# Setup order, spread maxima for a third tile, and a gate loaded by tile in a fused mLSTM, MoE and SoLU kernel

## What was changed

The input gate's row is loaded from ScalarE's queue beside the forget gate's. The copies of the turned gates go to VectorE, and TensorE spreads the ends of the chunks before the maxima of tile 0; the step to the running maximum of each row (`m_row`) comes earlier. TensorE spreads the maxima of tile 2 too, in the bank halves that are free by then, and the term that blocks the future is added with 16-bit operands. The output gate is loaded tile by tile into four buffers; ScalarE makes exp(-x) and VectorE adds 1 and takes the reciprocal. Three `w2` loads stand in the tiles and five behind them, and the `w1` loads of blocks 2 to 5 stand in the queue ahead of `w_out` and `w_in`.

```diff
-EARLY = 2
+EARLY = 3
 ...
-        gate_o = place("gate_o", [P, NT, DM])
+        gate_o = place("gate_o", [P, U, DM])
 ...
-        over = place("over", [P, P])
+        over = place("over", [P, P], BF16)
+        ident16 = place("ident16", [P, P], BF16)
 ...
+        spread_banks = ((ps_b[:, 0], ps_l), (ps_t[:], ps_r), (ps_b[:, 0], ps_l))
 ...
-            for k, row in enumerate((f_row, i_row)):
-                sp.dma_start(row[:], gates[k].rearrange("r (c s) -> c r s", c=NCH)).then_inc(gates_in, 16)
+            sp.dma_start(f_row[:], gates[0].rearrange("r (c s) -> c r s", c=NCH)).then_inc(gates_in, 16)
 ...
+            def load_og(t, u):
+                sp.dma_start(gate_o[:, u], og[:, t]).then_inc(og_in[u], 16)
 ...
                 load(u, u)
+                load_og(u, u)
 ...
                 store(t - U, t % U)
-                if t == U:
+                load_og(t, t % U)
+                if t == U + 1:
                     fold(w1_now[:, 0], w1[0], w1_in[0])
-                elif t % 2:
-                    load_w2((t - U) // 2)
+                elif t in (6, 8, 10):
+                    load_w2(t // 2 - 3)
 ...
-            for ex in range(U, E):
+            for ex in range(3, E):
                 load_w2(ex)
             sp.wait_ge(table_ready, 2)
             load_w1(1, 1)
+            for b in range(2, 6):
+                sp.wait_ge(b_hidden, 2 * (b - 1) + R)
+                load_w1(b, b % 2)
             for u in range(U):
                 sp.wait_ge(x_out[u], 16 * (NT // U))
             sp.dma_start(wout_sb[:], w_out.rearrange("(k p) n -> p k n", p=P)).then_inc(wout_in, 16)
             fold(win_sb, w_in, win_in)
-            with sp.Fori(0, (NBLK - 3) // 2) as i:
+            with sp.Fori(0, (NBLK - 7) // 2) as i:
                 for u in range(2):
-                    sp.wait_ge(b_hidden, 2 * (i * 2 + 1 + u) + R)
-                    load_w1(i * 2 + 2 + u, u)
+                    sp.wait_ge(b_hidden, 2 * (i * 2 + 5 + u) + R)
+                    load_w1(i * 2 + 6 + u, u)
 ...
             weigh_keys(1)
-            mask(2)
             for t in range(1, NT):
                 open_gate(t - 1)
                 if 2 <= t + 1 < NT - 2:
                     fade(t + 1)
                     weigh_keys(t + 1)
-                if t + 2 < NT:
+                if EARLY <= t + 2 < NT:
 ...
-            act.dma_start(gate_o[:, 0:U], og[:, 0:U]).then_inc(og_in[0], 16)
+            act.dma_start(i_row[:], gates[1].rearrange("r (c s) -> c r s", c=NCH)).then_inc(gates_in, 16)
+            act.preload_act_table_set("natural_log_exp_and_others")
 ...
-            act.wait_ge(og_in[0], 16)
-            act.activation(gate_o[:, 0:U], gate_o[:, 0:U], ACT.Sigmoid).then_inc(sigmoids, 1)
-            act.preload_act_table_set("natural_log_exp_and_others")
-            act.wait_ge(gates_turned, 1)
-            act.copy(abT[:].rearrange("p k r -> p (k r)"), ps_r[:, 0:2 * ROWS]).then_inc(turned_copied, 1)
-            act.wait_ge(turned_copied, 1)
+
+            def exp_gate(t):
+
+                act.wait_ge(og_in[t % U], 16 * (t // U + 1))
+                act.activation(gate_o[:, t % U], gate_o[:, t % U], ACT.Exp, scale=-1.0).then_inc(gate_e, 1)
 ...
             def grow(t):
 
-                if t < EARLY:
-                    act.wait_ge(spread_done, t + 1)
-                    near, far = ((ps_b[:, 0], ps_l), (ps_y, ps_t))[t]
-                else:
+                if t >= EARLY:
                     act.wait_ge(masked, t - EARLY + 1)
+                if t >= 2:
                     act.wait_ge(prob_ready, 2 * (t - 1))
                 for h in range(H):
                     if t < EARLY:
-                        m = (near, far)[h // 4][:, (h % 4) * P:(h % 4 + 1) * P]
+                        if h % 4 == 0:
+                            act.wait_ge(spread_done, 2 * t + h // 4 + 1)
+                        m = spread_banks[t][h // 4][:, (h % 4) * P:(h % 4 + 1) * P]
 ...
+            exp_gate(0)
+            act.wait_ge(turned_copied, 1)
             grow(0)
             act.wait_ge(factor_args, 3)
             act.activation(factors[:], factors[:], ACT.Exp).then_inc(factors_ready, 1)
             grow(1)
-            act.dma_start(gate_o[:, U:NT], og[:, U:NT]).then_inc(og_in[1], 16)
+            exp_gate(1)
+            grow(2)
             act.dma_start(noise_sb[:], noise).then_inc(rest_in, 16)
             act.dma_start(g_sb[:], g_ln).then_inc(rest_in, 16)
-            grow(2)
             for t in range(1, NT):
                 copy_xT(t - 1)
                 if t + 2 < NT:
                     grow(t + 2)
-                if t == 2:
-                    act.wait_ge(og_in[1], 16)
-                    act.activation(gate_o[:, U:NT], gate_o[:, U:NT], ACT.Sigmoid).then_inc(sigmoids, 1)
-                    act.preload_act_table_set("natural_log_exp_and_others")
+                if t + 1 < NT:
+                    exp_gate(t + 1)
 ...
+            dve.wait_ge(gates_turned, 1)
+            dve.tensor_copy(abT[:].rearrange("p k r -> p (k r)"), ps_r[:, 0:2 * ROWS]).then_inc(turned_copied, 1)
 ...
+            step(dve.tensor_tensor(by_chain(end_b[:]), seg_m[:, :, 1:NCH + 1], carry[:, :, 0:NCH], ALU.max))
             dve.wait_ge(starts_ready, 1)
-            step(dve.tensor_tensor(by_chain(end_b[:]), seg_m[:, :, 1:NCH + 1], carry[:, :, 0:NCH], ALU.max))
-            dve.wait_ge(turned_copied, 1)
-            dve.wait_ge(loc_copied, 1)
             dve.tensor_tensor(factors[:, 0], abT[:, 0], end_b[:], ALU.subtract).then_inc(factor_args, 1)
             dve.tensor_tensor(factors[:, 2], start_b[:], end_b[:], ALU.subtract).then_inc(factor_args, 1)
-            step(dve.tensor_tensor(mT[:], locT[:], start_b[:], ALU.max))
-            dve.tensor_tensor(factors[:, 1], start_b[:], mT[:], ALU.subtract).then_inc(factor_args, 1)
             dve.wait_ge(starts_turned, 1)
             step(dve.tensor_copy(start_c[0:ROWS], ps_r[0:ROWS, 5 * ROWS:5 * ROWS + 1]))
             dve.tensor_scalar(m_row[:], loc_row[:], start_c[0:ROWS], None, ALU.max).then_inc(m_ready, 1)
+            step(dve.tensor_tensor(mT[:], locT[:], start_b[:], ALU.max))
+            dve.tensor_tensor(factors[:, 1], start_b[:], mT[:], ALU.subtract).then_inc(factor_args, 1)
 ...
+                dve.wait_ge(gate_e, t + 1)
+                step(dve.tensor_scalar(gate_o[:, t % U], gate_o[:, t % U], 1.0, None, ALU.add))
+                step(dve.reciprocal(gate_o[:, t % U], gate_o[:, t % U]))
 ...
-            def spread_m(t):
-                banks = ((ps_b[:, 0], ps_l), (ps_y[:], ps_t[:]))[t]
-                for to in banks:
-                    pe.matmul(to, ident[:], over[:].unsqueeze(1).broadcast_to([P, 4, P]), start=True, stop=False,
+            def block_future(t):
+                for to in spread_banks[t]:
+                    pe.matmul(to, ident16[:], over[:].unsqueeze(1).broadcast_to([P, 4, P]), start=True, stop=False,
                               skip_group_check=True)
+
+            def spread_m(t, row):
                 for h in range(H):
                     r = t * H + h
-                    last = pe.matmul(banks[h // 4][:, (h % 4) * P:(h % 4 + 1) * P],
-                                     ident[0:ROWS, r:r + 1].broadcast_to([ROWS, P]), loc_row[:], start=False, stop=True,
+                    last = pe.matmul(spread_banks[t][h // 4][:, (h % 4) * P:(h % 4 + 1) * P],
+                                     ident[0:ROWS, r:r + 1].broadcast_to([ROWS, P]), row[:], start=False, stop=True,
                                      skip_group_check=True)
-                last.then_inc(spread_done, 1)
-
-            pe.wait_ge(over_ready, 2)
-            spread_m(0)
+                    if h % 4 == 3:
+                        last.then_inc(spread_done, 1)
+
+            pe.wait_ge(over_ready, 4)
+            block_future(0)
 
             last_row = ident[:, P - 1:P].broadcast_to([P, P])
-            pe.wait_ge(turned_copied, 1)
-            pe.wait_ge(loc_copied, 1)
+            pe.wait_ge(turned_copied, 2)
             pe.matmul(ps_r[:, 3 * ROWS:4 * ROWS], last_row, locT[:], start=True, stop=True)
             pe.matmul(ps_r[:, 4 * ROWS:5 * ROWS], last_row, abT[:, 1], start=True, stop=True).then_inc(ends_spread, 1)
-            spread_m(1)
+            spread_m(0, loc_row)
 ...
+            pe.wait_ge(starts_ready, 1)
+            pe.matmul(ps_r[0:ROWS, 5 * ROWS:5 * ROWS + 1], start_b[0:1], ones[0:1, 0:1], start=True, stop=True
+                      ).then_inc(starts_turned, 1)
 ...
                 if t >= 1:
                     pe.wait_ge(y_ready, t)
-                else:
-                    pe.wait_ge(decay_ready, 2)
 ...
                 if t == 0:
-                    pe.wait_ge(starts_ready, 1)
-                    pe.matmul(ps_r[0:ROWS, 5 * ROWS:5 * ROWS + 1], start_b[0:1], ones[0:1, 0:1], start=True, stop=True
-                              ).then_inc(starts_turned, 1)
+                    pe.wait_ge(m_ready, 1)
+                    block_future(1)
```

(30 more changed lines are left out.)

## The computation

```python
for t in range(S):                                   # recurrence, per batch and head
    m_new = np.maximum(f_gate[:, :, t] + m, i_gate[:, :, t])
    f_stab = np.exp(f_gate[:, :, t] + m - m_new)
    i_stab = np.exp(i_gate[:, :, t] - m_new)
    C = f_stab * C + i_stab * einsum('bhd,bhe->bhde', vt, kt)
    n = f_stab * n + i_stab * kt
    denom = np.maximum(np.abs(n @ qt), 1.0)
    y[:, :, t] = 1.0 / (1.0 + np.exp(-o_gate[:, :, t])) * (C @ qt) / denom
# experts: the two with the highest noisy logits
out[mask] += top2_w[mask, k, None] * (np.maximum(x[mask] @ w1[e], 0.0) @ w2[e])
# last layer
h = x @ w_in; solu = h * softmax(h)
return (layernorm(solu) * g_ln) @ w_out
```

## Where the time went without the edit

| | before |
|---|---|
| median of 3 runs | 557.49 us (552.84 to 558.45) |
| profiled execution, time | 561.92 us |
| profiled execution, span | 560.2 us |
| TensorE (PE) busy | 521.4 us, 93% |
| VectorE (DVE) busy | 175.5 us, 31% |
| ScalarE (ACT) busy | 134.1 us, 24% |
| GpSimd (POOL) busy | 103.3 us, 18% |
| granted TensorE clock, 10 to 20 us, 20 to 30, 30 to 35 | 1.00, 0.66, 0.65 |
| the same, 35 to 45, 45 to 50, 50 to 55, 55 to 80 | 1.00, 0.71, 0.61, 1.00 |
| the same, 120 to 150, 150 to 400 | 0.89, 1.00 |
| product of the first expert layer (PE L1123), 31 blocks | 121.1 us |
| wait for `w1` of a block (PE L1119) | 2.8 us, once |

### Profiler output for the unedited kernel

The page is one execution under the profiler, slowest core; times in us unless marked ns, Lnnn a source line. Parts: engine busy times, 40 slices in busy tenths (PEclk is TensorE's granted clock), DMA queues, the critical chain, the costliest instruction groups (busy, mean ns, idle before and its releaser), DMA issues.

```text
span 560.2 us, 9912 instructions
## 1 busy us (share of the span) xinstructions
PE 521.4 (93%) x3477; PEld 409.0 (73%) x3478; DVE 175.5 (31%) x453; ACT 134.1 (24%) x285; POOL 103.3 (18%) x133
## 2 busy tenths in 40 slices
PE   8499997288999999999999999999998899999996
PEld 7498996276878788888888887878776465565654
DVE  3344664820010101010101010101103767666653
ACT  4265451001111111111112121212111223333232
POOL 2254850220010101010101010100004212213000
PEclk9887998588999999999999999999999999999999
DMA  7799982998354554546463636364302111211000
GB/s 206 252 332 297 302 289 66 346 293 246 117 185 166 170 181 152 199 142 209 126 225 122 227 121 221 129 210 141 106 25 83 42 42 47 59 35 51 31 25 24
DMA packets 40352, 87.38 MB, mean 156 GB/s; under 512 B 4748, under 2 KB 21292, under 8 KB 40204
## 3 DMA queue, kind: packets, MB, share of 16 engines
q1 hardware_dynamic: 32284, 70.99, 38.8%
q0 software_dynamic: 2640, 9.01, 5.0%
q10 hardware_dynamic: 5408, 7.12, 4.1%
HBM read 78.05 MB, written 9.06 MB: 156 GB/s over the span
## 4 chain that ended last, share of the span: by engine, by line
PE 73%; DMA 3%; DVE 2%; issue 1%; POOL 1%; ACT 0%; SPq 0%; POOLq 0%; ACTq 0%; DVEq 0%
PE ps_y L1136 23%; PE ps_a L1123 21%; PE ps_y L1180 9%; PE ps_a L1119 6%; PE ps_a L1171 4%; PE ps_lr L1171 3%; PE ps_t L1100 2%; DMA w_now<-w 2%; PE ps_b L1189 2%; PE ps_a L1168 1%; PE ps_lr L1168 1%; PE ps_lr L950 1%; DMA yab<-y_dram,slot_idx 1%; DVE stats L870 0%; DVE u_sb L878 0%
## 5 line engine op out<-in xcount | busy, mean ns | idle before, releaser
L1136 PE MATMUL ps_y<-w_sb,hiddenT 128*128 x496 | 138.7, 433 | 0.6 <-ACT y_sb L592 0.6
L1123 PE MATMUL ps_a<-xT,w_now 128*128 128x128 f32 x992 | 121.1, 281 | 0.0
L1123 PEld LDWEIGHTS ps_a<-xT,w_now 128*128 128x128 f32 x992 | 115.2, 195 | 3.9 <-issue 0.2
L1136 PEld LDWEIGHTS ps_y<-w_sb,hiddenT 128*128 128x128 f32 x496 | 91.8, 190 | 35.4 <-issue 1.1
L850 DVE COPY xT<-ps_t 64x128 f32<-64x128 f32 x86 | 24.3, 282 | 260.7 <-PE ps_t L1100 260.1
L475 POOL DMA_INDIRECT xg<-x_dram,token_idx x31 | 29.5, 952 | 245.0 <-PE ps_t L1100 242.1
L584 ACT ACTIVATE hiddenT<-ps_a 128x512 f32<-128x512 f32 x62 | 37.0, 597 | 139.7 <-PE ps_a L1123 139.7
L1180 PE MATMUL ps_y<-wout_sb,hT 128*128 128x320 f32 x192 | 53.9, 434 | 1.9 <-DVE hT L907 1.9
L1180 PEld LDWEIGHTS ps_y<-wout_sb,hT 128*128 128x128 f32 x192 | 35.6, 190 | 16.1 <-DVE hT L907 2.4
L1119 PEld LDWEIGHTS ps_a<-xT,w_now 64*128 64x128 f32 x496 | 30.9, 192 | 18.4 <-issue 16.9
L592 ACT COPY y_sb<-ps_y 128x320 f32<-128x320 f32 x31 | 13.2, 425 | 126.8 <-PE ps_y L1136 126.8
(11 more groups left out here) (191 smaller groups left out, 470.5 us busy)
## 6 DMA issues: line engine op xcount, KB each, us to landing
w_now<-w SPq DMA_DIRECT2D x31, 1024.0 KB, 4.9
w_sb<-w SPq DMA_DIRECT2D x8, 1280.0 KB, 9.8
w_now<-w SPq DMA_DIRECT2D x62, 128.0 KB, 5.4
mb_sb<-m_dram SPq DMA_DIRECT2D x10, 512.0 KB, 7.3
y_dram<-y_sb ACTq DMA_DIRECT2D x31, 160.0 KB, 2.3
kvo_sb<-kvo SPq DMA_DIRECT2D x12, 324.0 KB
qk_sb<-qk SPq DMA_DIRECT2D x24, 160.0 KB
x_dram<-x_sb SPq DMA_DIRECT2D x12, 160.0 KB, 5.6
```

The costliest lines, as they stand in the source:

```text
L1123: last = pe.matmul(ps_a[:, f // 4, (f % 4) * P:(f % 4 + 1) * P], w1_now[:, u, k * F + f * P:k * F + (f + 1) * P], xT[:, k], start=False, s ...
L1136: last = pe.matmul(ps_y[:, 0:DM], hiddenT[:, u, k], w.rearrange("p o n -> p (o n)"), start=(k == 0), stop=(k == FT - 1))
```

## Forecast, written ahead of the run

It took TensorE as the limit of the first 122 us, with VectorE setting the changed tiles at about 6.4 us. About 5 us saved there and 5.5 at block 2: 557.5 - 5 - 5.5 = 547 us, range 540 to 555.

## Timing with the edit

Slower: a run takes 1.7% more time than it did.

| | before | after |
|---|---|---|
| median, first runs | 557.85 us (4 runs) | 566.95 us (4 runs) |
| ratio of these, 95% interval | | 1.0172 [1.0137, 1.0207] |
| median, a later set, all runs | 558.19 us (19 runs) | 562.51 us (12 runs) |
| median, the same set, without the slow runs | 558.10 us (18 runs) | 560.52 us (8 runs) |
| ratio of these, 95% interval | | 1.0042 [1.0010, 1.0074] |

The kernel became slower, by 0.4 to 1.7%, where 547 us was forecast. Runs more than 1.5% above the fastest of their kernel in a set count as slow and are left out of the ratio. The two sets differ by more than their intervals, so the sign is sure and the size is not.

The account below looks back on a forecast made before the run.

Parts of the forecast that it names:

- twelve longer tiles: In the tiles: twelve times 0.85 us, some 10 us, given back because VectorE sets the tile.
- the stop of the sigmoid: On ScalarE in the tiles: the stop and its slow stretch removed, 1.3 + 3.1 us saved.
- the wait for the first gated tile: TensorE's 6.30 us wait for gated tile 0, behind a mask loaded from memory, is removed.
- its slow stretch: After the wait for gated tile 0: the stretch at lower clock goes, about 3 us saved.
- 4 of setup: Before the tiles: earlier spreading of the chunk ends removes some 4 us of setup.
- 5.5 at block 2: Experts, block 2: the 2.8 us wait and the slow product behind it go, saving 5 to 6 us.
- 2.6 for spreading: On TensorE: the added spreading costs about 2.6 us.
- The tile that VectorE sets: In the tiles: reciprocal 2.2 us, with addition and gaps 2.6, makes the tile VectorE's at about 6.4 us.
- The rival in the forecast: TensorE, idle 0.85 us per tile, stays at lower clock; ten tiles take 8.7 us: about 570 us; slower by over 1%: 0.08.
- hides behind routing: After the tiles: one more expert load there was claimed to hide behind routing.

Follow-up runs that it names:

- the addition of two tiles: Kernel after with the first w1 and four w2 loads moved behind the tiles' last loads, 1 added as a broadcast column of ones: 560.23 us.
- setup and spreading alone: Kernel after with Sigmoid as before and the w1 loads of blocks 2 to 5 in their old place: 555.68 us, ratio 0.9961.

## Review

### Why the prediction was wrong

The forecast was 547 us; the kernel took 566.95 us, 1.7% more than before, and in a later set 560.5, 0.4% more. The main cause is the output gate's work on VectorE, 12 reciprocals and 12 additions: put alone on the kernel before it costs 2.56% (573.1 against 558.1 us, so 15.0 us where the forecast's terms make it 5.8: 10.2 for twelve longer tiles less 4.4 for the stop of the sigmoid), and taken off the kernel after it leaves 555.7 us with the old Sigmoid. The second cause is that the rest of the change gained 2.6 us (555.7 against 558.3) where the forecast's terms leave about 16: 6.3 for the wait for the first gated tile and 3 for its slow stretch, 4 of setup, 5.5 at block 2, less 2.6 for spreading.

**The tile that VectorE sets: the step that failed.** The forecast had seen that the reciprocal is dear and that a tile becomes VectorE's, at 6.4 us. (Its 1.7 us of idle time is a mean of ten tiles and would make it 6.2; a steady tile of before has 1.50, and with that 6.4 comes out.) The reciprocal was right: 2.2 us estimated, 2.15 measured, 25.8 us in all. The addition in front of it was put in at about 0.3 us, with the gaps. It takes 0.32 us alone, but up to 2.37 us when GpSimd is busy, because it starts in the middle of GpSimd's chain of the same tile (fade, key weights, mask, a table) and ends only with it: 12.8 us for twelve in the profile after, 16.6 us where no late transfer breaks GpSimd's chain. The tile became 8.3 us, seen in the distance of VectorE's `prob` operations in the profile after (55.00, 63.30, 71.61, 79.92): 1.9 us more than forecast in three tiles, and 1.2 and 1.0 us more in two earlier ones. The tile follows the addition: 6.38 us with an addition of 0.45, 7.6 with one of 1.66 (the addition of two tiles), 8.3 with 2.37, each time 5.9 us beside it. The Trainium skill says on the page SBUF — State Buffer, section Who interferes with whom, that a VectorE instruction in a two-port mode and a GpSimd instruction exclude each other for the whole instruction, and that one with two inputs in SBUF is excluded only by a GpSimd instruction that reads SBUF. The traces agree: the addition of a constant ended 0.19 us behind the last GpSimd instruction, an iota; the addition of two tiles ended 0.34 us behind the mask, while an iota ran on, and made the kernel 4 us faster (560.2 against 564.3). That the constant form is in such a mode no trace says; its speed fits (0.32 us, against 0.48 for two tiles). The reciprocal never changed from 2.15 us. Moving the addition to ScalarE, with the reciprocal kept, gave 559.2 us, 1.3 to 7.8 us less than the kernel after; only against the first set of runs is that clear of noise.

**Gains that were right as mechanisms.** The first `prob` came 5.3 us earlier (11.87 against 17.16; 4 were forecast), the single wait of 6.3 us for the first mask from memory and the sigmoid stop went. The stop is worth what was forecast or more: with maxima in time, Sigmoid in place of exponentials and logarithm costs 6.3 us (549.9 against 543.6), where 4.4 were forecast.

**Why they didn't sum: transfers.** The forecast took each gain as if the tiles were limited by TensorE alone; that was the second step that failed. The page before shows the DMA engines 0.9 to 1.0 busy from 30 to 80 us. The gains in the tiles bring them, in the traces kept, to a point where the 512 KB of maxima of a later tile, queued behind a `w1` or `w2` load of 1.28 MB, are not there. With the gate on ScalarE and all the rest of the change kept, GpSimd waited 20.2 us for them and the kernel took 557.8 us, like before. The same kernel with the first `w1` and four `w2` loads behind the last loads of the tiles took 543.6 us, 2.6% less than before. One of these alone is worth little: the loads moved on the kernel before gave 557.2, moved on the kernel after 564.3. The limits stand one behind another: VectorE's gate, then transfers, then TensorE. The setup and spreading alone gave 0.4%; its two tiles at the sigmoid stop took 10.2 and 9.1 us, GpSimd waited 12.0 us for maxima, and its block 0 was slow.

**A saving read off one execution.** The forecast took its savings from the profiled execution of before, 561.92 us, and subtracted them from a median of 557.5. That execution was 4 us longer than the median, so some of what it shows need not be in a usual one. Which part, no run shows: it is the only trace kept of that kernel.

**The clock.** The rival in the forecast, that idle time in each tile brings the lower clock throughout, was half right. It did not stay low, but the tile behind a wait of 2.69 us computed its values in 3.61 in place of 1.95 us, and the granted clock was 0.66 from 60 to 70 us, 0.83 from 30 to 40 and from 80 to 90. The first two of these stretches took no more than the period that VectorE set anyway; in the third VectorE waited 0.78 us for TensorE.

**The expert blocks.** At block 2 the forecast was right in the trace: alone on the kernel before, the new order of the `w1` loads removed the wait of 2.8 us and the slow product (5.84 to 3.84 us); block 3 started 5.8 us earlier. In the medians this was 0.57%, about 3 us, where 5.5 were forecast. What was wrong is that the fifth `w2` load behind the last stores of the tiles hides behind routing: in the profile after the first product of block 0 came 8.2 us behind the row numbers of the tokens (before 6.7), and its main part took 5.47 in place of 3.84 us, together 3.1 us. In the profiles of all seven executions with five `w2` loads there that part took 4.44 to 5.69 us; in all nine with four, the kernel before among them, 3.84. That the load itself delays the gather is only argued from the DMA engines, which were busy without a gap to that point, while before they were only 0.26 busy for 2 us.

**The size of the result** stays open in part: 1.0172 and 1.0042 don't overlap. A late transfer lets the addition slip past GpSimd (4.9 us for twelve additions when GpSimd waited 24.0 us, 16.6 us when it waited 2.5), so the same kernel has faster and slower courses. Two traces of the kernel after show it: 12.8 us of additions in an execution of 565.55 us, 16.6 us in one of 571.23, whose tiles ended 4.5 us later. No trace of an execution near 558 us was kept, so the other half of the spread of 558 to 571 us is not explained.

### What to carry to other kernels

Cost an elementwise operation on VectorE with what GpSimd does at that moment, not with its time alone: one of 0.32 us took 2.37 us. When a stage's engines, its transfers and a stop are all near the same period, a gain in one buys nothing until the next is moved too; ask after each gain which transfer must come earlier for it. Put large loads that nobody needs yet behind those that each step waits for. Before subtracting a saving from a median, see how far the profiled execution lies from it (here 4 us).

### What the runs showed of the hardware

- The reciprocal on VectorE took 2,153 ns for 128x320 in float32, where an addition of the same size took 316; 203, 229 and 2,153 ns for 8, 12 and 320 elements are 6.2 to 6.5 ns for each further element.
- Adding a scalar that comes from a tile (377 ns) costs little more than adding a constant (316 ns), and is held up by GpSimd in the same way (2.37 us at most, both).
- With 1.28 MB loads among them the 512 KB of maxima landed 9.5 us after issue (median, gate on ScalarE) and with these loads behind them 6.4 us; with the gate on VectorE it was 9.4 and 5.0 us.
- Exponential, logarithm and exponential on ScalarE took 1.46 us for 128x320, with no table change; Sigmoid for eight tiles with its two table loads stopped ScalarE for 4.9 us.
